# Gate products by neighbouring pairs, block totals in three steps, split squares, and one root moved ahead

### What does this kernel compute?

```python
mag = np.sqrt(a_re * a_re + a_im * a_im)
scale = np.minimum(mag, 0.999) / (mag + 1e-06)
a_re_n, a_im_n = (a_re * scale, a_im * scale)
for t in range(S):                       # S = 768, D = 48, B = 4, H = 8
    ar, ai = (a_re_n[:, :, t, :, None], a_im_n[:, :, t, :, None])
    new_re = ar * S_re - ai * S_im
    new_im = ar * S_im + ai * S_re
    kv = np.einsum('bhd,bhe->bhde', k[:, :, t], v[:, :, t])
    S_re, S_im = (new_re + kv, new_im)
    y[:, :, t] = np.einsum('bhd,bhde->bhe', q[:, :, t], S_re)
```

### What does the change do?

It has four parts. The products inside blocks of 8 are formed in another order: all neighbouring pairs first (`pairs`), then three steps of two elements per block (`next_pairs`). The first gate of each half is saved in `gsm` and replaced by one (`first_gates`). The block totals take three steps instead of seven, by doubling distance. `spread` raises `prodd` once for each column half, and its scratch moves, so that ScalarE's squares of the first half may be written during `spread(1)`. In ScalarE's order `root(0)` stands ahead of `keys(0, 0)` and `gate(0, 0)`.

```diff
@@ ScalarE, slot
                 prep(squares)
+                prep(root, 0)
                 if has_att:
                     keys(0, 0)
                 gate(0, 0)
-                prep(root, 0)
@@ VectorE, preparation
-                def times(out_, t, re, im):
...
-                def in_blocks(first, last):
...
-                def block_totals(first, last):
...
+                def first_gates():
+                    mark(dve.tensor_copy(gsm[L, 6], halves(g0)[:, :, 0, 0]))
+                    link(dve.tensor_copy(gsm[L, 7], halves(g1)[:, :, 0, 0]))
+                    mark(dve.memset(halves(g0)[:, :, 0, 0], 1.0))
+                    link(dve.memset(halves(g1)[:, :, 0, 0], 0.0))
+
+                def pairs():
+                    re, im = (g.rearrange("p (n i) -> p i n", i=2) for g in (g0, g1))
+                    m = [[t_[:, x * (COLS // 2):(x + 1) * (COLS // 2)] for x in range(2)] for t_ in (t0, t1)]
+                    mark(dve.tensor_tensor(m[0][0], re[:, 0], re[:, 1], ALU.mult))
+                    mark(dve.tensor_tensor(m[0][1], im[:, 0], im[:, 1], ALU.mult))
+                    mark(dve.tensor_tensor(m[1][0], re[:, 0], im[:, 1], ALU.mult))
+                    link(dve.tensor_tensor(m[1][1], im[:, 0], re[:, 1], ALU.mult))
+                    mark(dve.tensor_tensor(re[:, 1], m[0][0], m[0][1], ALU.subtract))
+                    link(dve.tensor_tensor(im[:, 1], m[1][0], m[1][1], ALU.add))
+
+                def next_pairs(n):
+                    if n == 1:
+                        mark(dve.tensor_copy(tb[:, 0, :, 0:2], rb[:, 0, :, 0:2]))
+                        link(dve.tensor_copy(tb[:, 1, :, 0:2], ib[:, 0, :, 0:2]))
+                    pair_ = slice(2 * n, 2 * n + 2)
+                    m = g2.rearrange("p (x c n) -> p x c n", x=2, c=2)
+                    last_ = tb[:, :, :, 2 * n - 1:2 * n]
+                    by_two = lambda x: m[:, x].rearrange("p c (n i) -> p c n i", i=2)
+                    mark(dve.tensor_tensor(by_two(0), last_.to_broadcast([LANES, 2, NBLK, 2]),
+                                           rb[:, :, :, pair_].to_broadcast([LANES, 2, NBLK, 2]), ALU.mult))
+                    link(dve.tensor_tensor(by_two(1), last_.to_broadcast([LANES, 2, NBLK, 2]),
+                                           ib[:, 0:1, :, pair_].to_broadcast([LANES, 2, NBLK, 2]), ALU.mult))
+                    mark(dve.tensor_tensor(tb[:, 0, :, pair_], by_two(0)[:, 0], by_two(1)[:, 1], ALU.subtract))
+                    link(dve.tensor_tensor(tb[:, 1, :, pair_], by_two(0)[:, 1], by_two(1)[:, 0], ALU.add))
+
+                def block_totals():
+                    ends = tb[:, :, :, BLK - 1].rearrange("p c (n k) -> p c n k", k=HALF // BLK)
+                    for step in range(3):
+                        a, z = 1 << step, HALF // BLK >> step + 1
+                        both = ends.rearrange("p c n (h s k) -> p c s (n h) k", s=2, k=a)
+                        now, was = both[:, :, 1], both[:, :, 0, :, a - 1:a]
+                        wide = [LANES, 2, 2 * GR * z, a]
+                        m = [m12[L, x, :, 0:2 * GR * z * a].rearrange("p c (n k) -> p c n k", k=a) for x in range(2)]
+                        mark(dve.tensor_tensor(m[0], now, was[:, 0:1].to_broadcast(wide), ALU.mult))
+                        link(dve.tensor_tensor(m[1], now, was[:, 1:2].to_broadcast(wide), ALU.mult))
+                        mark(dve.tensor_tensor(now[:, 0], m[0][:, 0], m[1][:, 1], ALU.subtract))
+                        link(dve.tensor_tensor(now[:, 1], m[0][:, 1], m[1][:, 0], ALU.add))
@@ spread
-                    m = [[scratch(g1, 0), scratch(g1, 1)], [scratch(g2, 0), scratch(g2, 1)]]
+                    m = [[scratch(g2, 0), scratch(g2, 1)],
+                         [scratch(g1, part), scratch(g0, part)]]
...
                     link(dve.tensor_tensor(now[1], m[0][1], m[1][0], ALU.add))
+                    dve.nop().then_inc(s["prodd"], 1)
@@ carry
-                    ar, ai = halves(g0)[:, :, 0, 0], halves(g1)[:, :, 0, 0]
+                    ar, ai = sm[:, 6], sm[:, 7]
@@ blocks, spreads
-                    in_blocks(1, BLK)
-                    block_totals(1, HALF // BLK)
+                    first_gates()
+                    pairs()
+                    for n in range(1, BLK // 2):
+                        next_pairs(n)
+                    block_totals()
                     carry()
...
                     spread(1)
-                    dve.nop().then_inc(s["prodd"], 2)
```

### Where does the old version spend its time?

The page is one execution under the profiler, slowest core; times in us unless marked ns, Lnnn a source line. Parts: engine busy times, 40 slices in busy tenths (PEclk is TensorE's granted clock), DMA queues, the critical chain, the costliest instruction groups (busy, mean ns, idle before and its releaser), DMA issues. The chain is left out here.

```text
span 1214.9 us, 15303 instructions
## 1 busy us (share of the span) xinstructions
PE 904.8 (74%) x5652; PEld 804.4 (66%) x5652; DVE 850.8 (70%) x1375; ACT 374.2 (31%) x650; POOL 257.7 (21%) x188
## 2 busy tenths in 40 slices
PE   0004795699599939976994999499669992099997
PEld 0003784588488828865883888388568882099997
DVE  4989778779877977887798679788852003266762
ACT  4023213332343243233323432432312211244551
POOL 0515111212301131122123012312120112501001
PEclk9999998799789969997997899699879996599999
DMA  9111331032104110410311041101000116467550
GB/s 233 59 39 51 122 108 37 19 85 76 43 14 134 33 31 19 135 45 19 107 54 42 14 133 33 33 18 52 27 7 21 53 39 245 157 209 241 196 194 22
DMA packets 48972, 97.13 MB, mean 80 GB/s; under 512 B 4902, under 2 KB 39224, under 8 KB 48896
## 3 DMA queue, kind: packets, MB, share of 16 engines
q1 hardware_dynamic: 32656, 72.91, 19.3%
q10 hardware_dynamic: 13680, 18.68, 5.3%
q0 software_dynamic: 2560, 4.51, 1.0%
HBM read 83.70 MB, written 15.77 MB: 82 GB/s over the span
## 5 line engine op out<-in xcount | busy, mean ns | idle before, releaser
L888 POOL TENSOR_TENSOR s_gsb<-s_asb,s_bsb 128x384 f32<-128x384 f32 x96 | 113.4, 1181 | 670.8 <-ACT s_bsb L478 670.8
L273 PE MATMUL ps<-s_qk 48*128 48x128 f32 x384 | 51.9, 355 | 235.3 <-DVE s_qk L745 229.9
L273 PEld LDWEIGHTS ps<-s_qk 48*128 48x128 f32 x384 | 38.6, 243 | 246.6 <-issue 142.5
L247 PE MATMUL ps<-s_wo,s_gsb 128*128 128x384 f32 x576 | 200.7, 487 | 0.0
L247 PEld LDWEIGHTS ps<-s_wo,s_gsb 128*128 128x128 f32 x576 | 106.0, 190 | 53.4 <-POOL s_gsb L888 0.3
L478 ACT COPY s_asb<-ps 128x384 f32<-128x384 f32 x96 | 45.9, 478 | 134.7 <-PE ps L233 133.5
L233 PE MATMUL ps<-s_xh,s_wah 128*128 128x384 f32 x288 | 83.6, 400 | 1.2 <-DVE s_xl L791 1.2
L478 ACT COPY s_bsb<-ps 128x384 f32<-128x384 f32 x96 | 45.7, 477 | 76.7 <-PE ps L233 76.7
L233 PE MATMUL ps<-s_xh,s_wbh 128*128 128x384 f32 x288 | 69.1, 348 | 0.0
L233 PE MATMUL ps<-s_xl,s_wah 128*128 128x384 f32 x288 | 68.5, 347 | 0.0
L233 PE MATMUL ps<-s_xh,s_wal 128*128 128x384 f32 x288 | 68.3, 347 | 0.0
(11 more groups left out here) (181 smaller groups left out, 2157.7 us busy)
## 6 DMA issues: line engine op xcount, KB each, us to landing
s_wo<-in_w_out ACTq DMA_DIRECT2D x95, 192.0 KB, 2.4
e_w1s<-in_w SPq DMA_DIRECT2D x8, 1536.0 KB
e_w2s<-in_w SPq DMA_DIRECT2D x8, 1536.0 KB
s_gre<-in_are_t SPq DMA_DIRECT2D x16, 336.0 KB, 3.4
s_gim<-in_aim_t SPq DMA_DIRECT2D x8, 672.0 KB, 5.5
s_qk<-in_k_t SPq DMA_DIRECT2D x8, 672.0 KB, 7.6
s_qk<-in_q_t SPq DMA_DIRECT2D x8, 672.0 KB, 5.4
s_vt<-in_v_t SPq DMA_DIRECT2D x8, 576.0 KB, 6.4
```

What stands on the lines that cost most here:

```text
L247: mm = pe.matmul(ps[:, DOWN + t, 0:DM], gsb[:, n % 2, t * P:(t + 1) * P], wo[:, f % WO_BUFS], start=(f == 0), stop=(f == NF1 - 1))
L273: mm = pe.matmul(ps[:, SC + v, pr * CH:(pr + 1) * CH], lanes(kf, pr, j, v), lanes(qf, pr, j, v), start=(c == 0), stop=(c == 1))
L888: pool.tensor_tensor(gsb[:, x % 2], asb[:, x % 2], bsb[:, x % 2], ALU.mult).then_inc(s["g_ready"], 1)
```

### How long did it take before?

| | us |
|---|---|
| median of three runs | 1217.03 |
| the profiled execution | 1216.79 |
| its span, first to last instruction | 1214.9 |
| attention and projections, to about | 1015 |
| VectorE busy | 850.8 (70%) |
| TensorE busy | 904.8 (74%) |
| ScalarE busy | 374.2 (31%) |
| GpSimd busy | 257.7 (21%) |

### What did the forecast say?

The seam's preparation chain, limited by ScalarE's arrival, was taken as the bound. Gains of 5.8 (start), 5.8 (slot 0), 24.0 (slots 1 to 6) and 8.3 us (root) sum to 43.9: 1217.0 to 1173.1 us, range 1164 to 1192.

### Did it help?

Run time went down by 3.8%.

The kernel after takes 1169.29 us (median of four runs, 1167.30 to 1170.79) against 1216.67 for the one before on the same chip: ratio 0.9616, 95% interval 0.9592 to 0.9641. That is 47 us less where 43.9 were forecast. The profiled execution has 1168.88 us around a span of 1167.1.

A forecast was written before the change was run, and what follows sets the result against it.

The forecast's parts named there:

- The bound: Seam between slots: TensorE's order sets the pace up to `low_part(2)`, then the preparation chain up to `q_made`.
- The cap: At `squares2`, ScalarE's old waits for `prodd` limit the gain of the preparation chain: 24.0 us over slots 1 to 6.
- The rival without a cap: `squares2` is not held up by the tenth gate: 54.7 us gained in all, 1162.3 us; chance 0.08.
- Part 1: From `low_part(2)` to `carry`: the new block products and totals take 20.4 us, 4.3 us less per preparation.
- The copies: Two copies of 384 elements in the new block-product stage: 1.0 us together, between 0.7 and 1.2.
- Part 2: At `squares2`: the first pair of squares runs beside `spread(1)`, 1.48 us less per preparation, up to ScalarE's old wait.
- Part 3: Behind the seam: `root(0)` first removes TensorE's wait for `keys(0, 1)`, 8.3 us in six slots.
- the rival that another takes its place: Moving `root(0)` gives nothing because another wait replaces the one removed: 1181.4 us; chance 0.08.
- The clock: At the seam TensorE's granted clock should fall to 1.2 GHz again and the slow stretch stay: nothing counted.
- The start: Ahead of slot 0 ScalarE only waits, so the shorter preparation gives its full 5.8 us.
- Slot 0: ScalarE's wait of 8.92 us there exceeds the preparation's saving, so the full 5.8 us is gained.

The follow-up runs named there:

- e3: Kernel after with root(0) back in its old place and prodd raised once by two, leaving only the new products and totals: ratio 0.9730.
- e4: Kernel after with prodd raised once by two behind both spreads, undoing the split of the squares: ratio 0.9645.
- e6: Kernel after with squares2 and inverse2 moved ahead of the tenth gate, behind gate 9: 1158.3 us, ratio 0.9512.
- e2: Kernel before with prodd raised after each spread and the spreads' scratch moved, nothing else: ratio 0.9887.
- e1: Kernel before with root(0) moved ahead of keys(0, 0) and gate(0, 0), nothing else: 1203.5 us, ratio 0.9908.
- e5: Kernel after with root(0) put back behind gate(0, 0): 1180.8 us, ratio 0.9702.
- e8: Kernel after with twelve extra VectorE products of 96 elements at various strides behind the last slot: 1169.0 us (one run).
- e7: Kernel after with squares2 between the two copies of the tenth gate and inverse2 behind the second: 1159.0 us, ratio 0.9520.
- e9: e6 with GpSimd's keys of the first half moved ahead of its last product: 1156.7 us, ratio 0.9514.

### Why was the prediction right?

- **The bound.** The seam between slots is the preparation, and all three parts shorten the slots, in the stretch that the prediction named for each.
- **The cap.** It set the result: 24.0 us for the six slots, whatever VectorE saves beyond; the stretch from `low_part(2)` to the squares lost 24.4. Shown by e3 (23.3 us with the products alone), e4 (the split is worth nothing there) and e6, where lifting it gave back 12.7 us. The rival without a cap (1162.3) falls, though it lies only 7 us from the measured time; e3 and e4 rule it out, not the total.
- **Part 1.** Sum 20.4 us for the new stage, 4.3 less. Without its four lengthened instructions (265.29, 268.39, 274.58 and 280.16, some 2.9 us) the stage has 19.8, so 4.9 less. Two terms make the difference. The copies took 0.7 us together (264.62 to 265.29), the low end of the 0.7 to 1.2 from which I took 1.0. The block totals took 4.4 (276.33 to 281.32, without the lengthening), not 4.8. Besides, four collisions with GpSimd fall into the shorter stage, where five did. In slots 1 to 6 the cap hides all this. `pairs` and `next_pairs` cost what was forecast.
- **Part 2.** 1.47 us when alone (e2, 8.8 us in six slots).
- **Part 3.** The term was 8.3 us, and it was too small by 1 to 2.5: the slots of e1's profile give 10.7, the table's first row 9.3 to 10.8. The intervals of e1 (about 11 us) and e5 (10.5) take in 8.3, so the times alone do not show it. The wait went as described, and the rival that another takes its place falls. The price was read from the matmuls' waits. The weight loads of the same matmuls (PEld), before and after, waited longer:

```profile
PEld ps L293 <- ACT s_ktn L497: 14.8, 9, 2.2
PEld ps L293 <- ACT s_ktn L497: 3.4, 3, 1.5
```

  In slots 1 to 6 of the kernel before they have 10.1 us where the matmuls have 8.2. That is nearer to the gain; that they are the better price was not tried by itself.
- **The clock.** I counted nothing for it, and over the six slots it gave nothing. TensorE's granted clock is at 1.2 GHz for 20.5 to 23.9 us around each of the seven seams in the loop before, and for 17.1 after. Windows of slot 2's seam, before and after (stretch, length, busy times of PE, PEld, DVE, ACT and POOL, granted clock, DMA share, GB/s):

```profile
321.00:341.00 20.00, 8.10 (x47) 7.48 (x48) 16.53 (x13) 3.74 (x6) 8.53 (x5) 0.50 0.09 26
306.10:323.10 17.00, 6.60 (x42) 6.08 (x43) 15.61 (x13) 6.00 (x8) 7.58 (x4) 0.50 0.07 20
```

  But the low stretch is shorter because it begins later, with the shorter idle. Counted from the slot's first scores it ends after 11.9 to 15.1 us before (mean of slots 1 to 6: 13.4) and after 12.8 to 14.4 now (13.5). In slot 2 alone it looks like a gain, 14.6 against 12.8, and other slots lose as much. e3 has the low stretches of 17.1 us at all seven seams without the root, and its first stretch in the table is 330.9 us against 330.1. So the 33.9 us of slots 1 to 6 are 24.4 behind `low_part(2)` and 9.5 ahead of it, the cap and the root, and none are the clock's.
- **The start.** 7.9 us against 5.8. From ScalarE's first squares (L423) to the first scores it is 84.2 us before and 78.6 after, so 5.6: 4.3 in e3 alone and 1.5 in e2 alone. The other 2.3 are luck: ScalarE waits 9.2 us for the constants' load instead of 11.5, which the change does not touch, and 11.7 in e8 with the same code.
- **Slot 0.** 4.6 us against 5.8. From `low_part(2)` to the next first scores it is 57.7 us before and 50.9 after, 6.7 less; ahead of `low_part(2)` it is 2.2 more. In e8, the same kernel there, the part behind is 51.1, and the part ahead 60.3 against 63.4 in after. What moves that first part is open, as are the 0.9 us by which 6.7 exceeds the term and the 1.4 us of the tail. That the misses of start and slot 0 partly cancel in the total is chance.

### What carries over to other kernels?

When a chain of several engines is shortened, read the wait of the next engine in it, slot by slot: its sum was the gain to within 1 us, and a second shortening of the same chain (the split squares) was worth nothing behind the first. Then look at where that engine stands in its own written order: here moving the squares gives some 12 us more (e6, e7). Count elements and their layout together: `pairs` and `next_pairs` pass 43% more elements and are cheaper, because these run at 1.03 ns each and not at 1.82, and in 18 instructions instead of 28. And before a gain is put down to a change of clock, sum the stretch over all slots and look at a run that has the one without the other: one slot pointed the wrong way here.

### What was not expected of the hardware?

- VectorE's copy of 384 elements in runs of two takes 0.38 us (L667), a product of 384 takes 0.56; a copy of 192 alone in their lines took as long (0.38, L656 before).
- Two-source products of VectorE beside GpSimd's take 2.6 and 2.4 us for 768 elements, alone 0.96 (e6 and e9). A sum of 5.1 us against 1.9, so that e9 gained nothing over e6.
- With a shorter idle at the seam the granted clock is low for 17.1 us instead of 20.5 to 23.9, at each of seven seams, and no time is won: the stretch begins later and ends where it did.
